# Softmax division moved from the exponentials to the head's output, with the reciprocals spread as rows through memory

## The diff under test

The exponentials of the first 30 heads are no longer multiplied by their reciprocals. They are transposed and multiplied with v as they are. VectorE forms a head's five columns of reciprocals in two instructions; TensorE transposes these columns (128x5) in the same bank as the third tile; VectorE copies the five rows out; SyncE stores them to device memory and reads them back as one row, broadcast to 64 partitions for each half. GpSimd multiplies the head's `OT` slice by that. What waited for `OT` (logits, rows of x) now waits for the product; the next use of the PSUM bank waits only for ScalarE's copy. The last two heads (of 32) are divided as before.

```diff
+KEPT = B * H - 2
+TURN = 2
...
+            def store_r(n):
+                sp.wait_ge(t_done[0], uses(0, ("p", n * NU + TURN)) + 1)
+                sp.dma_start(rrow[n, :].rearrange("(u p) -> u p", u=NU), rturn[0:NU, :]).then_inc(r_stored, 16)
+
+            def spread_r(n):
+                sp.wait_ge(r_stored, 16 * (n + 1))
+                if n:
+                    sp.wait_ge(ot_done, n)
+                for half in range(2):
+                    sp.dma_start(rspread[half * D:(half + 1) * D, :],
+                                 rrow[n:n + 1, half * HALF:(half + 1) * HALF].broadcast_to([D, HALF])).then_inc(r_spread, 16)
...
+                if n >= 2:
+                    spread_r(n - 2)
+                if 1 <= n <= KEPT:
+                    store_r(n - 1)
                 if n == B * H - 2:
                     sp.wait_ge(ttr_done, (B * H - 5) * NU)
                     load_expert(0, 0, range(W1C))
...
             def flip(t):
...
-                pe.wait_ge(norm_done, t + 1)
+                if n < KEPT:
+                    pe.wait_ge(exp_done, t + 1)
+                else:
+                    pe.wait_ge(norm_done, t + 1 - KEPT * NU)
...
+                    if n < KEPT and u == TURN:
+                        pe.wait_ge(rcp_done, n + 1)
+                        tr(pt[0][0:NU, NU * D:NU * D + P], rcp[:, n % 2 * NU:(n % 2 + 1) * NU], P)
...
                     if n >= 2:
-                        pe.wait_ge(ot_done, n - 1)
+                        pe.wait_ge(o_raw, n - 1)
...
+            def recip_head(n):
+                cols = slice(n % 2 * NU, (n % 2 + 1) * NU)
+                dve.wait_ge(exp_done, (n + 1) * NU)
...
+                nc.vector.reduce_sum(sden[:, cols], ssum[:, cols, :], AX.X).then_inc(den_done, 1)
+                dve.wait_ge(den_done, n + 1)
+                nc.vector.reciprocal(rcp[:, cols], sden[:, cols]).then_inc(rcp_done, 1)
...
+                if n < KEPT and u == TURN:
+                    if n:
+                        dve.wait_ge(r_stored, 16 * n)
+                    moved = nc.vector.tensor_copy(rturn[0:NU, :], pt[0][0:NU, NU * D:NU * D + P])
...
+            def scale_o(n):
+                h = n % H
+                pool.wait_ge(o_raw, n + 1)
+                pool.wait_ge(r_spread, 32 * (n + 1))
+                nc.gpsimd.tensor_tensor(OT[:, h, :], OT[:, h, :], rspread[:, :], ALU.mult).then_inc(ot_done, 1)
...
+            for n in range(KEPT):
+                high(n + 2)
+                qlow(n + 2)
+                klow(n + 2)
+                if n >= 2:
+                    scale_o(n - 2)
+            norm(KEPT * NU)
+            norm(KEPT * NU + 1)
+            list_constants()
+            for t in range(KEPT * NU + 2, TILES - 1):
+                norm(t)
+                if t in (KEPT * NU + 3, TILES - 2):
+                    scale_o(KEPT - 1 if t == TILES - 2 else KEPT - 2)
+            norm(TILES - 1)
```

More of the change, by code:

```diff
@@ L211, in build @@
         lacc = tmp("lacc", [P, B * HALF])
+        rspread = tmp("rspread", [P, HALF])
+        rturn = tmp("rturn", [P, P])
         zeros = tmp("zeros", [P, DM])
@@ L376, in build @@
         norm_done = sem("norm_done")
+        r_stored = sem("r_stored")
+        r_spread = sem("r_spread")
+        o_raw = sem("o_raw")
         t_ready = [sem(f"t_ready{i}") for i in range(2)]
@@ L449, in build @@
         C_XLO, C_HLO, C_Y, C_ADD = 2, 4, 2, 16
+        rrow = nc.dram_tensor("r_rows", (KEPT, NU * P), F32, kind="Internal").ap()
         xw = nc.dram_tensor("w_rows", (N + P, NE), F32, kind="Internal").ap()
@@ L932, in _ @@
             dve.sem_inc(hlo_done, C_HLO)
-            nc.vector.memset(ssum[:, :, 1:2], 1e-9).then_inc(eps_set, 1)
+            nc.vector.memset(ssum[:, :, :], 1e-9).then_inc(eps_set, 1)
             dve.wait_ge(c_loaded, CONSTS)
@@ L992, in recip @@
                 nc.vector.reduce_sum(sden[0:r, cols], ssum[0:r, cols, :], AX.X).then_inc(den_done, 1)
-                dve.wait_ge(den_done, n * len(RAT) + RDONE[u])
+                dve.wait_ge(den_done, KEPT + (n - KEPT) * len(RAT) + RDONE[u])
                 nc.vector.reciprocal(rcp[0:r, cols], sden[0:r, cols]).then_inc(rcp_done, 1)
+            def recip_head(n):
+                cols = slice(n % 2 * NU, (n % 2 + 1) * NU)
+                dve.wait_ge(exp_done, (n + 1) * NU)
+                if n >= 2:
+                    dve.wait_ge(t_ready[0], uses(0, ("p", (n - 2) * NU + TURN)) + 1)
+                nc.vector.reduce_sum(sden[:, cols], ssum[:, cols, :], AX.X).then_inc(den_done, 1)
+                dve.wait_ge(den_done, n + 1)
+                nc.vector.reciprocal(rcp[:, cols], sden[:, cols]).then_inc(rcp_done, 1)
             def evac0(t):
@@ L1001, in evac0 @@
                     dve.wait_ge(pv_done, n - 1)
-                nc.vector.tensor_copy(PT[n % 2][:, :, u * P:u * P + D], pt[0][:, 0:NU * D].rearrange("p (k s) -> p k s", k=NU))\
-                    .then_inc(t_done[0], 1)
+                moved = nc.vector.tensor_copy(PT[n % 2][:, :, u * P:u * P + D], pt[0][:, 0:NU * D].rearrange("p (k s) -> p k s", k=NU))
+                if n < KEPT and u == TURN:
+                    if n:
+                        dve.wait_ge(r_stored, 16 * n)
+                    moved = nc.vector.tensor_copy(rturn[0:NU, :], pt[0][0:NU, NU * D:NU * D + P])
+                moved.then_inc(t_done[0], 1)
             def x_evac(b, g, i):
@@ L1087, in _ @@
                         x_evac(*piece_with(x))
-                if t == NU - 1:
-                    recip(t - 1)
                 ttr(t)
-                if t >= 2 and (t - 2) % NU in RAT and t != NU:
+                if t - 2 >= KEPT * NU and (t - 2) % NU in RAT:
                     recip(t - 2)
+                n, u = divmod(t - NU, NU)
+                if u == 1 and 0 <= n < KEPT:
+                    recip_head(n)
                 early_routing(t)
@@ L1425, in oevac @@
                         act.wait_ge(t_ready[bank], uses(bank, ("x", b - 1, h // 4, i)) + 1)
-                nc.scalar.activation(OT[:, h, :], po[:, n % 2, 0:HALF], ACT.Copy).then_inc(ot_done, 1)
+                if n == KEPT:
+                    act.wait_ge(ot_done, KEPT)
+                nc.scalar.activation(OT[:, h, :], po[:, n % 2, 0:HALF], ACT.Copy).then_inc(o_raw if n < KEPT else ot_done, 1)
             def x_evac(b, g, i):
@@ L1602, in norm @@
                 i = t % (2 * NU)
-                pool.wait_ge(rcp_done, n * len(RAT) + RDONE[u])
+                pool.wait_ge(rcp_done, KEPT + (n - KEPT) * len(RAT) + RDONE[u])
                 nc.gpsimd.tensor_scalar(E[t % ER][0:r, 0:S], E[t % ER][0:r, 0:S], rcp[0:r, i:i + 1], 1.0, ALU.mult, ALU.mult)\
                     .then_inc(norm_done, 1)
+            def scale_o(n):
[3 more added lines that the diff above has]
+                nc.gpsimd.tensor_tensor(OT[:, h, :], OT[:, h, :], rspread[:, :], ALU.mult).then_inc(ot_done, 1)
             def list_constants():
```

## What the kernel has to compute

```python
scores = scale * np.matmul(q, k.transpose(0, 1, 3, 2))
...
scores = scores + bias.transpose(2, 0, 1)[None, :, :, :]
scores = scores - np.max(scores, axis=-1, keepdims=True)
attn = np.exp(scores)
attn = attn / (np.sum(attn, axis=-1, keepdims=True) + 1e-09)
return np.matmul(attn, v)
...
x = attn_out.transpose(0, 2, 1, 3).reshape(B * S, H * D)
logits = x @ w_gate
noisy_logits = logits + np.log1p(np.exp(x @ w_noise)) * noise
top2 = np.argpartition(-noisy_logits, 2, axis=1)[:, :2]
...
h = np.maximum(x[mask] @ w1[e], 0.0)
out[mask] += top2_w[mask, k, None] * (h @ w2[e])
```

## The kernel as it stood

| what | value |
|---|---|
| time, median of 3 | 790.21 us (788.03 to 790.56) |
| the profiled execution's own time / its span | 788.83 us / 786.6 us |
| TensorE matmuls, busy | 754.7 us (96%) |
| VectorE / ScalarE / GpSimd, busy | 481.4 / 392.9 / 382.7 us |
| L1604 GpSimd division of a tile, whole run | x160, 117.7 us, 745 ns each |
| L992 and L994 VectorE, row sum and reciprocal, 120 to 300 us | x72 each, 147 and 163 ns each |

### Profiler output for the unedited kernel

The page is one execution under the profiler, slowest core; times in us unless marked ns, Lnnn a source line. Parts: engine busy times, 40 slices in busy tenths (PEclk is TensorE's granted clock), DMA queues, the critical chain, the costliest instruction groups (busy, mean ns, idle before and its releaser), DMA issues.

```text
span 786.6 us, 18530 instructions
## 1 busy us (share of the span) xinstructions
PE 754.7 (96%) x6658; PEld 614.0 (78%) x6658; DVE 481.4 (61%) x1228; ACT 392.9 (50%) x844; POOL 382.7 (49%) x440
## 2 busy tenths in 40 slices
PE   4887999999999999999999999999999999999995
PEld 2435776776776765979998998998988988988984
DVE  6898898998998897976435344344344344353311
ACT  5997888888888887516233232232232242242200
POOL 0008999899899784045524414423413423423312
PEclk9998999999999999999999999999999999999998
DMA  7785443353353374229814804805715715613213
GB/s 164 215 232 157 115 135 108 105 163 107 105 166 104 92 221 149 64 38 302 270 52 81 267 5 79 267 14 77 257 20 81 246 22 101 225 36 57 42 22 46
DMA packets 51815, 98.49 MB, mean 125 GB/s; under 512 B 12832, under 2 KB 21792, under 8 KB 51744
## 3 DMA queue, kind: packets, MB, share of 16 engines
q1 hardware_dynamic: 40448, 74.55, 30.9%
q0 software_dynamic: 10720, 22.72, 15.3%
q10 hardware_dynamic: 576, 0.29, 0.2%
HBM read 66.38 MB, written 20.53 MB: 110 GB/s over the span
## 4 chain that ended last, share of the span: by engine, by line
PE 81%; DVE 4%; DMA 3%; issue 2%; ACT 1%; POOL 0%; POOLq 0%; DVEq 0%; ACTq 0%
PE ps L799 27%; PE po L816 24%; PE po L711 10%; PE ps L629 9%; PE pt L656 6%; DMA out_rows<-ys,iscat 2%; PE pt L635 2%; PE pt L670 1%; PE pt L643 1%; ACT work L1390 1%; DVE ohlo L1105 1%; DVE hT L1138 0%; DMA xg<-x_rows,rowi 0%; DMA xg<-x_rows,igath 0%; DVE wlo L1013 0%
## 5 line engine op out<-in xcount | busy, mean ns | idle before, releaser
L816 PE MATMUL po<-whi,hT 128*128 128x512 f32 (+1 forms) x640 | 161.2, 396 | 0.1
L799 PE MATMUL ps<-xT,whi 128*128 128x310 f32 (+1 forms) x960 | 159.9, 305 | 0.0
L1537 ACT ACTIVATE hT<-ps 128x310 fp32r<-128x310 f32 x112 | 48.2, 430 | 197.6 <-PE ps L799 197.6
L799 PEld LDWEIGHTS ps<-xT,whi 128*128 128x128 f32 x960 | 142.3, 189 | 0.8
L816 PEld LDWEIGHTS po<-whi,hT 128*128 128x128 f32 (+1 forms) x640 | 118.0, 188 | 25.8 <-DVE hT L1138 0.6
L1299 DVE SCALAR_TENSOR_TENSOR hT<-ps,hT 128x310 fp32r<-128x310 f32 x112 | 53.9, 481 | 133.1 <-ACT hT L1537 133.1
L1604 POOL TENSOR_SCALAR work<-work,rcp 128x576 f32<-128x576 f32 (+1 forms) x160 | 117.7, 745 | 20.5 <-DVE rcp L994 19.5
L1390 ACT ACTIVATE work<-ns,nmax 128x576 f32<-128x576 f32 (+1 forms) x160 | 123.1, 770 | 3.3 <-DVE nmax L981 3.1
L981 DVE CUSTOM_DVE_ANT_0 ns<-ps,slab 128x576 f32<-128x576 f32 (+1 forms) x160 | 119.8, 750 | 7.6 <-PE ps L629 5.9
L1646 POOL DMA_INDIRECT xg<-x_rows,igath x38 | 42.0, 1105 | 155.2 <-DVE ys L1314 73.7
L1659 POOL DMA_INDIRECT out_rows<-ys,iscat x35 | 60.2, 1720 | 96.7 <-DMA out_rows<-ys,iscat 66.6
(11 more groups left out here) (182 smaller groups left out, 1097.3 us busy)
## 6 DMA issues: line engine op xcount, KB each, us to landing
wraw<-in_mw SPq DMA_DIRECT2D x64, 512.0 KB, 10.5
slab<-work SPq DMA_DIRECT2D x33, 288.0 KB, 3.7
qraw<-in_qT SPq DMA_DIRECT2D x64, 144.0 KB, 2.8
vs<-in_v SPq DMA_DIRECT2D x32, 160.0 KB, 2.3
out_rows<-zeros SPq DMA_DIRECT2D x32, 152.0 KB
kraw<-in_kT SPq DMA_DIRECT2D x64, 72.0 KB, 2.4
x_rows<-xnat SPq DMA_DIRECT2D x8, 576.0 KB, 4.1
xg<-x_rows,igath POOLq DMA_INDIRECT x38, 3.7
```

The lines of the kernel that those rows point to most:

```text
L799: mm = nc.tensor.matmul(ps[n % 4 // 2][:, n % 2, 0:w], w1s[i][pw][:, c, f * P:(f + 1) * P], x[px][:, c, :], start=j == 0 and c == 0, stop= ...
L816: mm = nc.tensor.matmul(po[0:m, (i + t) % 2, :], hT[px][:, at:at + m], w2s[i][pw][:, c, :], start=j == 0 and c == 0, stop=j == 2 and c == ...
```

## Timing with the edit

The kernel now needs 1.2% more time.

The changed kernel takes 798.52 us (median of 4, 798.06 to 799.07) against 789.62 us before: a ratio of 1.0115, 95% interval 1.0096 to 1.0134, so 8.9 us slower. The profiled execution has a span of 796.4 us.

A forecast was written before the change was run, and what follows sets the result against it. The prediction took TensorE to bound the attention stage. Its terms, 3.3 us (transposes) + 1 (logits' waits) - 1 (ramp), gave about +3 us, so 793 us, range 787.5 to 797.5.

The forecast's parts named there:

- What bounds the kernel: Attention stage: TensorE alone sets the pace, busy 60.00 of 60.00 us; GpSimd, busy 55.58 us, is not waited for.
- The way to the other side: Attention stage: full GpSimd does hold up transposes; 0.2 us back per head, 6 us, time about 787 us; no separate chance.
- The transpose: TensorE, each of 30 heads: one more transpose with 128 moving columns, 0.11 us each, 3.3 us in all.
- VectorE's copy: VectorE, each head: gains a small copy, loses four short instructions of about 0.6 us; has slack at 53.77 of 60.00 us.
- The logits' wait: Gate logits of three batches: each may wait 0.2 to 0.5 us for the product and a handover, about 1 us.
- The ramp: From 60 to 75 us: TensorE waits partly for VectorE, which loses short instructions; about 1 us comes back.
- The end of the attention stage: Stays as it is, though the first expert's weights are requested later, behind a store of reciprocals.
- the likelier outcome, slower: Whole kernel: slower had chance 0.50, within 0.3% 0.28, faster by over 0.3% 0.22.
- the rivals: Follow-up experiments' other explanations, among them: way through memory, product on GpSimd and DMA traffic carry the cost; no chance given.
- The other way on which the change could have cost time: Reciprocals' way through memory: has whole heads of time; GpSimd's product should last about 0.80 us, nearly all off the path.

## Afterwards

### Why the prediction was wrong

**What slowed the kernel.** The main cause is what the change put on TensorE to turn the reciprocals from columns into rows: one transpose per head, and a PSUM bank that comes free later. Added alone to the old kernel, with every division still on GpSimd, the transpose and VectorE's copy of the five rows brought it from 789.65 to 798.53 us; the whole change took the kernel from 789.62 to 798.52 us. Per head they cost 0.36 us. With the transpose alone added the kernel took 794.16 us, against 788.95 us without it, and a head was 0.20 us longer, so the transpose costs 0.20 us and the held bank 0.16 us.

**What bounds the kernel: right.** The prediction said that TensorE sets the pace in the attention stage and that the almost full GpSimd is not waited for. GpSimd's busy time fell from 55.58 to 32.08 us in 60 us and TensorE gained nothing by it in the steady part: from head 9 to head 15 the changed kernel falls back 2.15 us on the old one, and the old kernel with only the transpose and the copy added, GpSimd still full, 2.17 us. The way to the other side that the prediction held strongest, 0.2 us back per head because the full GpSimd holds up transposes, did not come.

**The transpose: right mechanism, wrong size.** It was priced at 0.11 us, a quarter of a row of four that run back to back (0.44 us). Alone behind a group of value products it costs 0.20 us: its matmul starts at 144.86 us and the third tile's own transposes at 145.06 us. For 30 heads that is 6.0 us instead of 3.3 us. Why a lone one costs nearly twice as much was not isolated; in the same chain the first small transpose behind a value product also shows 0.19 or 0.20 us and the next ones 0.06 us.

**VectorE's copy: the step that failed.** The prediction called it a small copy on an engine with slack, and left it out of the sum. VectorE does have slack over the stretch, but the copy reads the very bank that TensorE writes next, and the bank is released only when it ends. The change puts 0.27 us of work between the end of a tile's copy and the next tile's transposes, of which 0.16 us shows, 4.8 us for 30 heads. The Trainium skill, page "PSUM — Partial Sum Buffer", section "PSUM bank collisions raise a hardware error", says that two engines must not touch one bank in the same 32-partition quadrant at once, even at different columns; by that rule TensorE may not write the bank while the five rows, which lie in partitions 0 to 4 of it, are still being read. No run here shows a collision, and releasing the bank between the copies was not tried.

**The logits' wait: right.** Predicted at 0.2 to 0.5 us for each of three batches, about 1 us. From head 7 to head 9 the changed kernel falls back 0.83 us on the old one, and the old kernel with the turn added 0.58 us: the product costs 0.25 us there, and the same difference stands at heads 15 to 17 and 23 to 25, 0.75 us in all.

**The ramp: right direction, too small.** About 1 us was expected back in the first 15 us of the attention stage. The first head's output was 2.40 us earlier, 0.17 us of it because the stage itself began earlier. In the old kernel TensorE idled 1.47 us for VectorE at 66 us and then ran from 66 to 74 us at a mean granted clock of 0.57, which is mostly the lower level, 1.2 GHz; in the changed one the clock is 1.00, so 2.4 GHz, throughout. Moving only VectorE's reciprocals in the old kernel gave nothing (789.76 against 789.65 us): TensorE then stood 0.90 us just where GpSimd's split of k came late, and the clock fell there. The old kernel with the turn added won nothing in the ramp: its first head was 1.10 us earlier, from a start of the stage that was 1.29 us earlier, with its clock down as before. So the gain belongs to the change, to VectorE's fewer and later reciprocals and GpSimd's relief together; how it divides between them is open, and each figure is of one profiled execution. The fall of the clock is hardly the main part: in a kernel with the change but without the turn it fell to 0.50 from 66 to 70 us too, and the first head was still 2.0 us earlier, counted from the start of the stage.

**The end of the attention stage: it was to stay as it is, and did not.** The last read of reciprocals took 6.4 us to land instead of 2.8 us, and GpSimd's last product waited 2.63 us for it. It and the division behind it then ran beside twelve of VectorE's instructions for the experts, two of which took 0.95 and 0.80 us instead of 0.31 us and ended with GpSimd's. The twelve took 3.82 us instead of 2.69 us, 1.1 us on the path. That GpSimd's instructions held them up is read from these times; no kernel moved the product.

**The sum.** With the measured sizes of the predicted terms and of the copy it is 6.0 + 4.8 + 0.75 - 2.4 = 9.2 us; measured are 8.9 us. That they are so near is partly luck. The terms belong to the attention stage, and the first expert's matmuls start only 8.1 us later, though the 1.1 us at the stage's end are in that as well: the last heads hide part of the price per head (the old kernel with the turn added is 8.40 us behind at head 27 and 8.6 us at the first expert's matmuls, though two more heads have their turn in between). Behind it the profiled executions part by another 1.7 us, of which one slow scatter is 1.2 us; why is open. The direction and the likelier outcome, slower, were forecast; +3 us was a third of it, and 798.52 us lies above the range.

**What the rivals leave.** The other way on which the change could have cost time, the store of the reciprocals, their read and the product, is on the path only for the logits and at the end of the stage, as told above: the read lands in 2.8 us in the median, and GpSimd waited for it once in 30 heads. In a kernel that kept the product and the way through memory but not the turn, the heads did not drift between its stalls (1.91, 1.91, 1.92 and 1.92 us ahead of the old kernel at heads 0 to 3, then 9.24, 9.08, 9.07 and 9.06 us behind at heads 8 to 11). That kernel took 824.32 us: its loads of q and k came late, behind a store in pieces of 12 bytes, a larger read and a product in six pieces. Which of the three weighs most was not isolated. How fast the change would be with no turn and no such store is open.

### What to carry to other kernels

Before work is moved off an engine that is not waited for, list what the move adds to the one that is: here 24 us per 60 us came off GpSimd, and 0.36 us per head on TensorE undid more than the 2.2 us that the change won in the ramp. A small copy out of PSUM is priced by the bank, not by its engine's slack: ask who writes that bank next, and when. And price a lone instruction from a row where it stands alone: here it cost 0.20 us, and a row of four back to back gave 0.11 us each.

### What the runs showed that was not expected

- A lone fp32 transpose with 128 moving columns takes 0.20 us of TensorE between a value product and another tile's transposes; four back to back take 0.44 us.
- One store of 640 single elements of 4 bytes per head took 8.48 us in the profile, and the read behind it 10.93 us, where it takes 2.8 us in the median without such a store; the kernel went from 798.5 to over 910 us. Pieces of 12 bytes still ended at 824 us.
- In the ramp of the old kernel the granted clock fell to 0.50 behind a gap of 1.47 us in TensorE's work. With that gap shortened to 0.45 us the fall came about 6 us later, behind one of 0.90 us. A gap of 1.08 us in the changed kernel, and one of 1.07 us in the kernel with the moved reciprocals, left the clock at 1.00, and in the kernel with pieces of 12 bytes the clock was at 0.50 from 66 us on, with no gap above 0.6 us from 60.5 us up to then. The length of a single gap does not tell.
- Two VectorE instructions of 128x128 that otherwise take 0.31 us took 0.95 and 0.80 us beside a GpSimd product of 0.80 us and a GpSimd division of 0.74 us, and ended when those did.
